# Attention and routed experts on one core: q and k fetched as pairs of tokens, other copies of their transposes, weights queued behind the last loads of v

### What does this kernel compute?

```python
def _attn_ref(q, k, v):                    # (4, 8, 576, 64) each
    factor, Sd, scale = 4, S // 4, 1.0 / np.sqrt(D)
    def sm_attn(qq, kk, vv):
        s = scale * np.matmul(qq, kk.transpose(0, 1, 3, 2))
        a = np.exp(s - np.max(s, axis=-1, keepdims=True))
        a = a / (np.sum(a, axis=-1, keepdims=True) + 1e-09)
        return np.matmul(a, vv)
    q_d, k_d, v_d = (x.reshape(B, H, Sd, factor, D).mean(axis=3) for x in (q, k, v))
    out_up = np.repeat(sm_attn(q_d, k_d, v_d), factor, axis=2)
    mask = np.abs(pos[:, None] - pos[None, :]) < factor
    scores = np.where(mask, scale * np.matmul(q, k.transpose(0, 1, 3, 2)), -1e9)
    ...
    return out_up + np.matmul(attn, v)

def _moe_ref(x, w_gate, w_local, w1, w2):  # x (4, 576, 512), 8 experts
    ...                                    # e per token: argmax of x @ w_gate, or the last token's
    h = np.maximum(x[b, s] @ w1[e], 0.0)   # 512 -> 1024
    out[b, s] = p[e] * (h @ w2[e])         # 1024 -> 512
```

### What does the change do?

A unit's q and k are fetched with two neighbouring tokens side by side on a partition, one head at a time. A transpose then gives one head, even tokens on partitions 0 to 63 and odd tokens on 64 to 127, and each half is copied to the head's partitions with a stride of two; where ScalarE made 4 copies of 128 rows per unit it makes 8 of 64 rows (in the first unit VectorE makes four of these). In the queue the weights of the first expert stand behind the last two loads of the windows of v, where they stood ahead of them. The repeats are 6 products of 256 columns instead of 12 of 128. The guard of the sums moves into an additional row of the products with v, so the additions on VectorE fall away, and constants are filled in part by VectorE instead of GpSimd.

```diff
-    WARM, WARM_FIRST, WARM_TILES = 16, 5, 16
+    WARM, WARM_FIRST, WARM_TILES = 12, 6, 16
...
+        def tokens_of(par, a, h, e):
+            return qk_t[64 * h:64 * h + 64, par, a, :].rearrange("d (n e) -> d e n", e=2)[:, e]
+        def transposed(h, e):
+            return bank[TBANK[h]][64 * e:64 * e + 64, 0:GW]
...
-                        sp.dma_start(dst[:, par, :, h, :],
-                                     src[one(u), h, :, :].rearrange("o (t p) d -> p (o t) d", p=QT)
+                        sp.dma_start(dst[:, par, h, :].rearrange("p (j n) -> p j n", j=HALF),
+                                     src[one(u), h, :, :].rearrange("o (j p e) d -> p (o j) (e d)", j=HALF, e=2)
...
             load_qk(0, 0)
+            load_qk(1, 1)
             load_v_raw(0, 0)
-            load_qk(1, 1)
+            sp.wait_ge(s_padv, 1)
             load_v_win(0, 0)
...
+            load_v_win(UNITS - 2, 0)
+            load_v_win(UNITS - 1, 1)
             load_w1(0)
             load_w2(0)
-            load_v_win(UNITS - 2, 0)
-            load_v_win(UNITS - 1, 1)
...
-            step(nc.gpsimd.memset(v_win[:, :, :, HD:VW], 1.0))
-            step(nc.gpsimd.memset(v_pool[:, :, :, :, HD:VW].rearrange("p a t h d -> p (a t) h d"), 1.0))
-            step(nc.gpsimd.memset(p_near[:].rearrange("p t h w -> p (t h w)"), 0.0))
...
+            def guards():
+                pool.wait_ge(s_padg, 3)
+                sums = v_win[:, :, :, HD:VW]
+                step(nc.gpsimd.affine_select(out=sums, in_=sums, compare_op=ALU.is_gt, fill=GUARD, base=64 + WIN,
+                                             pattern=[[0, 2], [0, NS], [0, 1]], channel_multiplier=-1))
...
                 near_masks()
             pool_qk(0, 0)
+            step(nc.gpsimd.tensor_copy(ident_b[:], ident[0:QP, 0:QP]))
+            guards()
...
-                nc.scalar.copy(qk_t[:, par, g // 2, (g % 2) * GW:(g % 2 + 1) * GW],
-                               bank[TBANK[g % 2]][:, 0:GW]).then_inc(s_tr_out, 1)
+                for e in range(2):
+                    nc.scalar.copy(tokens_of(par, g // 2, g % 2, e), transposed(g % 2, e)).then_inc(s_tr_out, 1)
...
-                nc.vector.tensor_scalar(r_near[:], o[:, :, :, HD], GUARD, None, ALU.add).then_inc(s_recip, 1)
-                nc.vector.reciprocal(r_near[:], r_near[:]).then_inc(s_recip, 1)
+                nc.vector.reciprocal(r_near[:], o[:, :, :, HD]).then_inc(s_recip, 1)
...
-                    last = nc.tensor.transpose(bank[TBANK[g % 2]][:, i * QT:(i + 1) * QT],
-                                               src[:, par, t, :, :].rearrange("p h d -> p (h d)"),
+                    last = nc.tensor.transpose(bank[TBANK[h]][:, j * QT:(j + 1) * QT],
+                                               src[:, par, h, j * 2 * HD:(j + 1) * 2 * HD],
...
-                for j in range(2):
-                    for i in range(HALF):
-                        for part in range(2):
-                            last = mm(bank[6 + j][0:QP, i * 2 * HD:(i + 1) * 2 * HD], rep_r[:, i, 0:QP],
-                                      o_pool_r[:, part, j * 2 * HD:(j + 1) * 2 * HD], start=(part == 0), stop=(part == 1))
+                for i in range(HALF):
+                    for part in range(2):
+                        last = mm(bank[6 + i // 2][0:QP, i % 2 * 4 * HD:(i % 2 + 1) * 4 * HD], rep_r[:, i, 0:QP],
+                                  o_pool_r[:, part, :], start=(part == 0), stop=(part == 1))
```

More of the change, by code:

```diff
@@ L63, in build @@
     VW = HD + 1
+    KN = WIN + 1
+    KP = SD + 1
     assert GW == 2 * SD
@@ L162, in carve @@
                 f"p ({' '.join(names)}) -> p {' '.join(names)}", **dict(zip(names, shape)))
-        q_in = carve(0, QT, 2, NT, 2, HD)
-        k_in = carve(0, QT, 2, NT, 2, HD)
+        q_in = carve(0, QT, 2, 2, NT * HD)
+        k_in = carve(0, QT, 2, 2, NT * HD)
         v_part = carve(0, PC, 2, 2, 2, HD)
@@ L176, in build @@
         cen_near = carve(1, QP, 2, NT, WIN)
-        p_pool = carve(1, PC, 2, 2, SD)
+        p_pool = carve(1, PC, 2, 2, KP)
         p_near = carve(1, QP, NT, 2, 64)
-        v_pool = sb("v_pool", [PC, 2, 2, 2, VW])
+        v_pool = sb("v_pool", [PC + 1, 2, 2, 2, VW])
         top_pool = sb("top_pool", [PC, 2, 2])
         top_near = sb("top_near", [QP, 2, NT])
-        pt_pool = sb("pt_pool", [PC, 2, 2 * SD])
+        pt_pool = sb("pt_pool", [PC + 1, 2, 2 * SD])
         pt_near = sb("pt_near", [128, NT, QP])
@@ L253, in build @@
         s_const, s_constp, s_ident, s_mask = sem("s_const"), sem("s_constp"), sem("s_ident"), sem("s_mask")
-        s_pads, s_reps = sem("s_pads"), sem("s_reps")
+        s_padm, s_padg = sem("s_padm"), sem("s_padg")
+        s_pads, s_padv, s_padn, s_reps = sem("s_pads"), sem("s_padv"), sem("s_padn"), sem("s_reps")
         s_wg = sem("s_wg")
@@ L257, in build @@
         s_v_in, s_vr_in = [sem("s_v_in0"), sem("s_v_in1")], [sem("s_vr_in0"), sem("s_vr_in1")]
-        s_tr, s_tr_out = sem("s_tr"), sem("s_tr_out")
+        s_tr, s_tr_out, s_tr_odd = sem("s_tr"), sem("s_tr_out"), sem("s_tr_odd")
         s_part, s_pooled, s_vpart, s_vpool = sem("s_part"), sem("s_pooled"), sem("s_vpart"), sem("s_vpool")
@@ L353, in _ @@
             load_qk(0, 0)
+            load_qk(1, 1)
             load_v_raw(0, 0)
-            load_qk(1, 1)
+            sp.wait_ge(s_padv, 1)
             load_v_win(0, 0)
             load_v_raw(1, 1)
+            load_qk(2, 0)
             load_v_win(1, 1)
-            load_qk(2, 0)
             load_v_raw(2, 0)
@@ L415, in step @@
                 pool.wait_ge(s_constp, count[0])
-            nc.gpsimd.memset(warm[:], 0.0).then_inc(s_warm, 1)
+            nc.gpsimd.memset(warm[:], 1.0).then_inc(s_warm, 1)
             step(nc.gpsimd.memset(ident[:], 0.0))
@@ L421, in _ @@
             pool.sem_inc(s_ident, 1)
-            step(nc.gpsimd.memset(v_win[:, :, :, HD:VW], 1.0))
-            step(nc.gpsimd.memset(v_pool[:, :, :, :, HD:VW].rearrange("p a t h d -> p (a t) h d"), 1.0))
-            step(nc.gpsimd.memset(p_near[:].rearrange("p t h w -> p (t h w)"), 0.0))
-            pool.sem_inc(s_pads, 1)
-            step(nc.gpsimd.tensor_copy(ident_b[:], ident[0:QP, 0:QP]))
+            def guards():
[3 more added lines that the diff above has]
+                                             pattern=[[0, 2], [0, NS], [0, 1]], channel_multiplier=-1))
+                step(nc.gpsimd.affine_select(out=sums[0:64], in_=sums[0:64], compare_op=ALU.is_gt, fill=GUARD, base=WIN,
+                                             pattern=[[0, 2], [0, NS], [0, 1]], channel_multiplier=-1))
+                sums_p = v_pool[:].rearrange("p a h c d -> p (a h c) d")[:, :, HD:VW]
+                step(nc.gpsimd.affine_select(out=sums_p, in_=sums_p, compare_op=ALU.is_gt, fill=POOL * GUARD, base=PC,
+                                             pattern=[[0, 8], [0, 1]], channel_multiplier=-1))
+                pool.sem_inc(s_pads, 1)
             def near_mask(rows, first, t0, t1, off):
@@ L437, in near_masks @@
             def near_masks():
-                step(nc.gpsimd.memset(mask[:].rearrange("p t w -> p (t w)"), 0.0))
+                pool.wait_ge(s_padm, 1)
                 near_mask(QP, 64, 0, NT - 1, QS - WSTART[1])
@@ L445, in near_masks @@
                 near_mask(64, 0, 1, NT, QT - WSTART[2])
-                pool.sem_inc(s_mask, 1)
             def pool_qk(u, par):
                 for a in range(2):
-                    wait(pool, s_tr_out, 4 * u + 2 * a + 2)
+                    wait(pool, s_tr_out, 8 * u + 4 * a + 4)
+                    if isinstance(u, int) and u == 0:
+                        pool.wait_ge(s_tr_odd, 2 * a + 2)
                     t4 = qk_t[:, par, a, :].rearrange("p (s r) -> p s r", r=POOL)
@@ L471, in pool_v @@
                 wait(pool, s_opool, u - 1)
-                nc.gpsimd.tensor_tensor(v_pool[:, par, :, :, 0:HD].rearrange("p h c d -> p (h c) d"),
+                nc.gpsimd.tensor_tensor(v_pool[0:PC, par, :, :, 0:HD].rearrange("p h c d -> p (h c) d"),
                                         vp[:, :, 0, :], vp[:, :, 1, :], ALU.add).then_inc(s_vpool, 1)
@@ L486, in _ @@
             pool_qk(0, 0)
+            step(nc.gpsimd.tensor_copy(ident_b[:], ident[0:QP, 0:QP]))
+            pool.sem_inc(s_mask, 1)
+            guards()
             pool_v(0, 0, 0)
@@ L626, in exp_pool @@
                 wait(act, s_ptp, 2 * u)
-                nc.scalar.activation(p_pool[:].rearrange("p h c s -> p (h c s)"),
-                                     cen_pool[:].rearrange("p h c s -> p (h c s)"),
+                nc.scalar.activation(p_pool[:, :, :, 0:SD], cen_pool[:],
                                      ACT.Exp, scale=SCALE / POOL / POOL).then_inc(s_expp, 1)
@@ L641, in pool_out @@
                     wait(act, s_ptp, 2 * u + h + 1)
-                    nc.scalar.copy(pt_pool[:, h, :], bank[TBANK[h]][0:PC, 0:GW]).then_inc(s_ptp_out, 1)
```

(64 more changed lines are left out.)

### Where does the old version spend its time?

The page is one execution under the profiler, slowest core; times in us unless marked ns, Lnnn a source line. Parts: engine busy times, 40 slices in busy tenths (PEclk is TensorE's granted clock), DMA queues, the critical chain, the costliest instruction groups (busy, mean ns, idle before and its releaser), DMA issues.

```text
span 504.9 us, 13313 instructions
## 1 busy us (share of the span) xinstructions
PE 463.4 (92%) x4254; PEld 376.9 (75%) x4262; DVE 260.9 (52%) x403; ACT 201.0 (40%) x347; POOL 195.0 (39%) x254
## 2 busy tenths in 40 slices
PE   7989999999589649899999999999999999999981
PEld 3778888888367525688888888888888888888861
DVE  0668888888366685552543552255255555522220
ACT  2545655655148320242443452335436363422220
POOL 7877777777029301203203204220420606042200
PEclk9989999999799855999999999999999999999997
DMA  8967777879655542305246231532636464221100
GB/s 157 189 135 160 174 160 162 179 168 349 136 127 144 197 156 43 22 23 221 81 155 224 89 126 63 208 100 110 229 117 260 143 258 152 93 67 34 42 25 6
DMA packets 95152, 69.22 MB, mean 137 GB/s; under 512 B 66318, under 2 KB 80142, under 8 KB 95120
## 3 DMA queue, kind: packets, MB, share of 16 engines
q1 hardware_dynamic: 90624, 57.78, 41.2%
q0 software_dynamic: 4496, 11.03, 7.1%
HBM read 59.34 MB, written 10.76 MB: 139 GB/s over the span
## 4 chain that ended last, share of the span: by engine, by line
PE 81%; POOL 5%; DVE 4%; SPq 3%; issue 3%; DMA 1%; ACT 1%; POOLq 0%; DVEq 0%; ACTq 0%
PE psum L1327 51%; PE psum L1345 4%; PE psum L1073 3%; PE psum L1167 3%; PE psum L1155 2%; PE psum L1140 2%; PE psum L1305 2%; SPq L327 2%; PE psum L1061 2%; PE psum L1229 2%; PE psum L1102 2%; PE psum L1085 1%; PE psum L1239 1%; PE psum L1116 1%; DMA early<-v 1%
## 5 line engine op out<-in xcount | busy, mean ns | idle before, releaser
L1327 PE MATMUL psum<-w_ring,xg_t 128*128 x552 | 133.9, 398 | 2.3 <-DVE xg_t L1000 1.6
L1327 PE MATMUL psum<-w_ring,h_t 128*128 x552 | 134.3, 398 | 1.7 <-issue 1.7
L1327 PEld LDWEIGHTS psum<-w_ring,xg_t 128*128 128x128 f32 x552 | 102.3, 189 | 24.9 <-issue 2.7
L1327 PEld LDWEIGHTS psum<-w_ring,h_t 128*128 128x128 f32 x552 | 102.0, 188 | 24.7 <-issue 1.9
L573 POOL DMA_INDIRECT out<-tile_bufs,to_row x23 | 23.6, 1024 | 197.8 <-DVE tile_bufs L1015 197.8
L988 DVE TENSOR_TENSOR w_ring<-w_ring (+1 forms) x28 | 62.9, 2288 | 26.0 <-ACT w_ring L701 26.0
L1000 DVE TENSOR_TENSOR xg_t<-psum,xg_t 128x512 fp32r<-128x512 f32 x24 | 16.5, 689 | 85.5 <-ACT xg_t L715 76.9
L722 ACT ACTIVATE tile_bufs<-psum 128x512 f32<-128x512 f32 x46 | 25.0, 595 | 88.0 <-PE psum L1327 88.0
L701 ACT CAST w_ring<-w_ring (+1 forms) x28 | 52.0, 1907 | 17.6 <-DMA w_ring<-moe_w 17.6
L729 ACT CAST h_t<-psum 128x512 fp32r<-128x512 f32 x46 | 24.8, 591 | 74.0 <-PE psum L1345 73.9
L1015 DVE TENSOR_SCALAR tile_bufs<-psum,slot_w 128x512 f32<-128x512 f32 x23 | 17.2, 749 | 56.8 <-PE psum L1327 52.9
(11 more groups left out here) (168 smaller groups left out, 622.5 us busy)
## 6 DMA issues: line engine op xcount, KB each, us to landing
w_ring<-moe_w SPq DMA_DIRECT2D x16, 2048.0 KB, 9.2
early<-q SPq DMA_DIRECT2D x32, 144.0 KB, 2.7
early<-k SPq DMA_DIRECT2D x32, 144.0 KB, 3.2
early<-v SPq DMA_DIRECT2D x16, 288.0 KB
x_rows<-early SPq DMA_DIRECT2D x48, 96.0 KB, 2.5
early<-v SPq DMA_DIRECT2D x32, 120.0 KB
early<-v SPq DMA_DIRECT2D x64, 13.5 KB
early<-v SPq DMA_DIRECT2D x32, 15.0 KB
```

The costliest lines, as they stand in the source:

```text
L1327: ins = mm(bank[b][:, :], rows, w_ring[:, bass.ds(at + (off + c * width + n * 512), 512)], start=(c == 0 and k == 0), stop=(c == chunks - ...
```

### What were the times without the change?

| what | value |
|---|---|
| time, median of 3 runs | 505.42 us (504.96 to 505.71) |
| the profiled execution's own time, and its span | 506.64 us, 504.9 us |
| TensorE matmuls busy, whole span | 463.4 us (92%) |
| ScalarE, VectorE, GpSimd busy | 201.0, 260.9, 195.0 us |
| 0 to 29 us: TensorE, GpSimd busy | 23.32, 23.04 us |
| 29 to 105 us: TensorE, VectorE, GpSimd, ScalarE busy | 76.00, 62.66, 57.67, 42.78 us of 76.00 |
| 105 to 131 us: TensorE busy, busy share of the DMA engines | 20.45 us of 26.00, 0.89 |
| 131 to 146 us: TensorE busy, granted clock | 12.73 us of 15.00, 0.83 |
| 205 us to the end: TensorE busy | 286.65 us of 300.00 |

### What was predicted before the run?

It took GpSimd to bound the start, gapless TensorE the repeating units, and loads of v their end. Terms: -7.5 us (end), +3.5 us (units), -1 us (start), sum -5 us, so 500.4 us, between 494 and 507 us.

### What happened to the run time?

Change in run time: +1.2%.

The changed kernel takes 512.49 us (median; before 505.57 us in the same comparison). The ratio is 1.0117, with a 95% interval of 1.0084 to 1.0150: slower by 1.2%, or about 6 us. Some executions of the kernels ran longer, at a lower granted clock; the ratios leave these out and the medians beside them do not, so the two need not divide exactly. The profiled execution has a span of 513.2 us where that of before had 504.9 us.

The account below looks back on a forecast made before the run.

Parts of the forecast that it names:

- the strongest way to a slower kernel: Repeating units: ScalarE's longer copies before every wait stretch each by 0.9 us or more, ending at 509 us; slower overall 0.20.
- the start: Before the units, where GpSimd sets the time: it loses fillings and gains three selects, -1 us.
- The wait at the end of the units: TensorE's wait for v behind w1 and w2: 6.65 us gone, about 1 us more for the clock, -7.5 us.
- their term: ScalarE's copies in repeating units: 0.70 us a pair, twice as many add 1.4 us per unit, probability transposes 0.65 us later.
- credit for the repeats: Repeating units, TensorE: the repeats, 1.37 us for 12, give back some 0.4 us with half the count.
- the forecast's 0.25 us: Net growth of each of 13 repeating units, later transposes less what the repeats give back: +3.5 us in all.

### Why was the prediction wrong?

The forecast was 500.4 us, 5 us faster; measured were 512.5 us, about 6 us slower. Main cause: the eight copies of half height into which ScalarE's four were split. In the traces eleven units went from 7.26 to 8.25 us each, 10.9 us. With the whole copies and their loads and transposes put back alone, the units went back to 7.26 us, and the kernel took 503.1 us (ratio 0.992 to the kernel before, where the full change has 1.0117, two per cent apart). Splitting the copies alone in the kernel before made a unit 8.5 us long at full clock. The forecast had named this as the strongest way to a slower kernel, at 0.9 us or more a unit and 509 us; a unit grew by 0.99 us. Between the forecast of -5 us and the +8.3 us of the two traces lie 13.3 us: 9.4 us are the units (12.9 us for 13 of them, where 3.5 us were forecast), 2.5 us the start, 2.3 us a lower clock and 0.3 us the routing and the experts, less 1.2 us won at the end of the units.

- **The wait at the end of the units was judged right.** The forecast took 7.5 us off for the loads of v that stood behind the weights. The trace shows the wait gone, the granted clock behind it at 1.00 instead of 0.83, and the stretch from the last unit to the logits 8.7 us shorter. With the whole copies put back, and units as short as before, this stretch is still 6.8 us shorter, so the slower units are not what removed the wait. Moving the loads alone in the kernel before gave a ratio of 0.985 (0.971 to 0.998). The weights are issued at 138.4 us instead of 113.0 us, and ScalarE shows no wait for them before the routing.

- **The copies were named, and their term was mis-sized.** The forecast priced two more pairs of copies at the price of the pairs in the trace, 0.70 us each, so 1.4 us per unit. They cost 2.1 us: the two groups of four took 1.74 and 1.72 us where the pairs had taken 0.70 and 0.67 us. The step that failed is that price: the 0.70 us held an overlap, since two copies of 395 ns began about 0.3 us apart, and the halves lost it. Split in the kernel before without any other change, the four halves began 0.41 to 0.42 us apart and took 1.64 us; sorted so that most neighbours work on the same rows, 1.40 us. So the overlap is lost where copies change between the two halves of the rows. With the sorted halves a unit grew by 0.67 us (7.26 to 7.93 us), which is close to what the forecast had for twice as many copies (0.65 us) ahead of its credit for the repeats. The stride of two adds the rest: 415 ns a copy, and 394 ns where the pairs were made so that the halves go to runs of 96 columns (510.4 us in all).

- The Trainium skill, in "ScalarE: Activation LUTs" under "What ACT_TABLE_LOAD costs", says that back-to-back activations overlap by about 93 ns. The whole copies here agree (two of 395 ns in 0.70 us, so 90 ns); copies that alternate between the two halves of the partitions do not (none).

- **The chain then did the rest.** Both groups of copies stand on one chain with the exponential between them, so what the lost overlap and the stride add counts in full: 3.46 us for 8 copies, less 4 x 0.70 us, is 0.66 us per unit. Added to the forecast's 0.25 us that is 0.91 us; measured were 0.99 us. The rest may lie at the exponential, where the copies of k no longer overlap its end by 0.10 us; that was not tried.

- **The credit for the wider repeats was given without asking what runs beside them.** 0.4 us per unit was counted. With the whole copies back and the wide repeats kept, a unit still took 7.26 us, because near scores, maximum, subtraction, exponential and transposes make a second chain as long as TensorE's own work. In the changed kernel itself the repeats are on the chain behind the copies, 0.74 us instead of 1.18 us, so the credit held there by another way than was thought.

- **The start had the wrong sign.** It was put at -1 us, because GpSimd has fewer fillings; it became +1.5 us. GpSimd was ready 2 us sooner, but its first sums began only 0.43 us sooner, since they wait for ScalarE's first copies: its table load of 1.28 us had run at 0.83 us, before any wait, and now runs at 5.87 us, behind the wait for the first transposes. Behind the first sums GpSimd now makes a cast that had stood ahead of them (0.28 us) and the three selects of the guards (0.95 us), so its first sum of v begins at 12.54 us instead of 11.02 us; from there to the third unit both kernels take 17.7 us. So the time taken off GpSimd became waiting (1.81 us), and the work that was added came where nothing is waited for. With the whole copies put back the start was no shorter (31.54 us to the third unit, before 28.76 us).

- **Two units at a lower clock.** The two units after the start grew by 4.3 us, of which about 2.0 us are the same copies (twice 0.99 us). In this stretch the granted clock of TensorE was 0.67 of full speed (before: 0.89), a mean between its levels of 1.2 and 2.4 GHz; ahead of it TensorE had been busy 22.19 of 30.2 us (before: 23.32 of 29.0 us). With the whole copies back it was 0.82. Whether the later start, the fewer filling products (matmuls whose result is not used) or chance made the difference was not tried.

### What carries over to other kernels?

The price of an instruction that runs back to back is the distance of its starts, and that holds only for neighbours of the same kind: before splitting a copy, look whether its pieces will alternate between partitions. An engine that is not the busiest can still set a stretch (ScalarE was busy for 58% of the eleven units before and 76% after) when its work lies in one row between two visits of the busiest engine; follow one unit through the chain with the new lengths instead of adding up busy time. And before counting a saving on the busiest engine, look for the second chain that ends at the same moment.

### What did the runs show of the hardware?

- ScalarE's copies of 288 columns from PSUM take 393 to 397 ns at 64, 72, 73 or 128 rows, so half the rows save nothing (no stride in these).
- Copies of whole height, and neighbours on the same 64 rows, overlap by about 0.1 us (two of 395 ns in 0.70 us, two of 393 ns in 0.69 us); neighbours on rows 0 to 63 and 64 to 127 do not, with the bank changed between them or not (starts 0.41 to 0.42 us apart). The full condition stays open: copies of rows 0 to 63 began 0.02 us behind an exponential of rows 0 to 71, copies of 128 rows 0.10 us before its end.
- Writing every second 32-bit column of SBUF instead of neighbouring ones cost 21 ns in a copy of 288 columns (415 against 394 ns).
- The load of ScalarE's table can take over the wait of the first instruction behind it: 1.28 us at 0.83 us before, and at 5.87 us after; with the whole copies put back it also waited, to 7.27 us. What decides its place stays open. The Trainium skill has the same length for it (about 1283 ns, "ScalarE: Activation LUTs", "What ACT_TABLE_LOAD costs").
